# Two buffers for moments and normalised x, an earlier q and k on ScalarE, and MLP operands made one by one, in a fused attention and MLP kernel

### Which function is being tuned?

```python
def _attn_ref(q, k, v, g_q, g_k):                 # (4, 12, 448, 64) each
    rmsnorm = lambda x, g: x / np.sqrt(np.mean(x * x, -1, keepdims=True) + 1e-06) * g
    scores = 1.0 / np.sqrt(64) * rmsnorm(q, g_q) @ rmsnorm(k, g_k).transpose(0, 1, 3, 2)
    attn = np.exp(scores - scores.max(-1, keepdims=True))
    return attn / (attn.sum(-1, keepdims=True) + 1e-09) @ v

def _moe_ref(x, g_ln, w_ch1, w_ch2):              # x (4, 448, 768), w_ch1 (768, 3072)
    mu = x.mean(-1, keepdims=True)
    xn = (x - mu) / np.sqrt(((x - mu) ** 2).mean(-1, keepdims=True) + 1e-06) * g_ln
    return x + np.maximum(xn @ w_ch1, 0.0) @ w_ch2

def _moe2_ref(x, U, V, w_ch1, w_ch2):             # U (448, 32), V (32, 448)
    u = x + (x.transpose(0, 2, 1) @ U @ V).transpose(0, 2, 1)
    return u + np.maximum(u @ w_ch1, 0.0) @ w_ch2

def reference(...):                               # attention, then the two MLPs
    x = attn_out.transpose(0, 2, 1, 3).reshape(4, 448, 768)
    return _moe2_ref(_moe_ref(x, ...), ...)
```

### What does the change do?

The moments, their variance and `rstd` get two buffers, and so does the normalised x on its way to memory (`st_n`), with a semaphore each. ScalarE forms the high part of q at the end of step 1 of a pair in place of step 2, and that of k at the end of step 2 in place of the start of step 3. The 21 operands (7 for each of 3 columns) of stage 0 are made one in each of 21 steps of the attention that aren't the last of a pair, from step 65 on, and their 4 tiles are loaded and waited for singly. Some normalisations move to other steps. In the later stages the operands of two columns alternate and start sooner, and the mixing between the stages begins 6 products sooner. The core of the diff:

```diff
-    make_at = {}
-    for c, first in enumerate((66, 77, 88)):
-        for off in range(-2, 8):
-            make_at.setdefault(("step", first + off + off // 3), []).append((0, c, off))
+
+
+    MADE = ((P1, P3, P2, P5, P7, P6, P4), (P1, P7, P5, P3, P2, P6, P4))
+    load_made_at, sum_made_at, high_made_at, low_made_at = {}, {}, {}, {}
+    slots = [n for n in range(65, N) if n % NI != NI - 1][:7 * HC]
+    for c in range(HC):
+        at = slots[7 * c:7 * c + 7]
+        for k, n in zip(MADE[0], at):
+            high_made_at.setdefault(("step", n), []).append((0, c, k))
+            low_made_at.setdefault(("step", n + (n % NI == 2)), []).append((0, c, k))
+        for k, n in ((P5, at[1]), (P7, at[1]), (P6, at[2]), (P4, at[3])):
+            sum_made_at.setdefault(("step", n), []).append((0, c, k))
+        for tile in range(4):
+            n = 63 if c == 0 else slots[7 * c - 7 + (3, 4, 6, 5)[tile]] + 1
+            load_made_at.setdefault(("step", n), []).append((0, c, tile))
     for s in range(1, STAGES):
         first = number["M", s - 1, NJ - 1, 0]
-        for c in range(HC):
-            for off in range(-2, 8):
-                make_at.setdefault(("prod", first + (0, 3, 5)[c] + off), []).append((s, c, off))
-
-
-    MIX_FROM, MIX_STEP, ITEMS = 10, 22, 2 * HC
+        for c, ats in enumerate(((-5, -3, -1, 1, 2, 4, 6), (-4, -2, 0, 2, 3, 6, 10), (5, 7, 8, 8, 9, 10, 11))):
+            for k, n in zip(MADE[1], ats):
+                high_made_at.setdefault(("prod", first + n - 1), []).append((s, c, k))
+                low_made_at.setdefault(("prod", first + n), []).append((s, c, k))
+            for k, n in ((P5, ats[0]), (P7, ats[0]), (P6, ats[3]), (P4, ats[4])):
+                sum_made_at.setdefault(("prod", first + n), []).append((s, c, k))
+            for tile in range(4):
+                load_made_at.setdefault(("prod", first + (-10, -8, 2)[c]), []).append((s, c, tile))
+
+
+    MIX_FROM, MIX_STEP, ITEMS = 4, 22, 2 * HC
...
-        moments = sb("moments", [TP, NI, 2])
-        var4 = sb("var4", [TP, NI])
-        rstd4 = sb("rstd4", [TP, NI])
+        moments = sb("moments", [TP, 2, NI, 2])
+        var4 = sb("var4", [TP, 2, NI])
+        rstd4 = sb("rstd4", [TP, 2, NI])
...
+        st_n1 = sb("st_n1", [P, S], c=own)
         e_t = (e_t0, e_t1)
+        st_n = (st_n, st_n1)
...
-            XN_AT[4 * (PB * (b + 1) + 2) + ((0, 4, 8, 12, 16, 20), (0, 2, 4, 6, 8, 10), (0, 4, 8, 12, 14, 16))[b][c]] = t
+            XN_AT[4 * (PB * (b + 1) + 2) + ((0, 4, 8, 12, 16, 20), (0, 1, 4, 5, 8, 9), (0, 4, 8, 12, 13, 16))[b][c]] = t
...
-                def load_made(s, c):
-                    tiles = make_tiles(s, c)
-                    src = xnrm if s < 2 else xres
-                    b = 2 * (s % 2)
+                def load_made(s, c, n):
+                    b, cc = 2 * (s % 2) + n % 2, c + n // 2 * HC
                     if s == 0:
-                        sp.wait_ge(xn_out, 16 * (PB + HC + c + 1))
+                        u = PB * b + cc
+                        sp.wait_ge(xn_out[u % 2], 16 * (u // 2 + 1))
                         if c:
-                            sp.wait_ge(inlo_done[c - 1], made(0, P4))
+                            sp.wait_ge(inlo_done[c - 1], made(0, (P5, P7, P4, P6)[n]))
+                            sp.wait_ge(tin_done[c - 1], 4)
                     else:
+                        sp.wait_ge(inlo_done[c], made(s - 1, P4))
                         if s == 1:
-                            sp.wait_ge(xn_out, 16 * NP_)
+                            for i in range(2):
+                                sp.wait_ge(xn_out[i], 8 * NP_)
                         else:
-                            sp.wait_ge(mx_out, 32 * ITEMS * (s - 1))
-                            sp.wait_ge(inlo_done[c], made(s - 1, P4))
+                            sp.wait_ge(mx_out, 32 * (ITEMS * (s - 2) + HC * (n % 2) + cc // 2 + 1))
                         if c == 2:
                             sp.wait_ge(hlo_done, 4 * NG * s)
-                    for n, (bb, cc) in enumerate(((b, c), (b + 1, c), (b, c + HC), (b + 1, c + HC))):
-                        sp.dma_start(tiles[:, n], src[bb, cc]).then_inc(make_in[c], 16)
+                    sp.dma_start(make_tiles(s, c)[:, n], (xnrm if s < 2 else xres)[b, cc]).then_inc(make_in[c][n], 16)
...
-                                all_made(sp, prods[n][1] + 1)
...
-                    nc.gpsimd.tensor_tensor(rstd4[:], var4[:], m_half[:TP, :NI], ALU.pow).then_inc(rstd_done, 1)
-
-                def make_sums(s, c, off):
-                    n = 4 * s
+                    wait(pool, norm_done, PB * (b - 1))
+                    nc.gpsimd.tensor_tensor(rstd4[:, b % 2], var4[:, b % 2], m_half[:TP, :NI], ALU.pow).then_inc(rstd_done, 1)
+
+                def make_sum(s, c, k):
                     b11, b12, b21, b22 = (make_tiles(s, c)[:, x] for x in range(4))
-                    if off == 2:
-                        pool.wait_ge(make_in[c], 64 * (s + 1))
-                        pool.wait_ge(inlo_done[c], made(s, P1))
-                        nc.gpsimd.tensor_tensor(b11, b12, b11, ALU.subtract).then_inc(tin_done[c], 1)
-                        pool.wait_ge(tin_done[c], n + 1)
-                        nc.gpsimd.tensor_tensor(b12, b22, b12, ALU.subtract).then_inc(tin_done[c], 1)
-                    if off == 3:
-                        pool.wait_ge(tin_done[c], n + 2)
-                        pool.wait_ge(inlo_done[c], made(s, P3))
-                        nc.gpsimd.tensor_tensor(b22, b22, b11, ALU.subtract).then_inc(tin_done[c], 1)
-                    if off == 4:
-                        pool.wait_ge(tin_done[c], n + 3)
-                        pool.wait_ge(inlo_done[c], made(s, P2))
-                        nc.gpsimd.tensor_tensor(b21, b21, b22, ALU.subtract).then_inc(tin_done[c], 1)
+                    for n in {P5: (0, 1), P7: (3,), P6: (), P4: (2,)}[k]:
+                        pool.wait_ge(make_in[c][n], 16 * (s + 1))
+                    wait(pool, tin_done[c], 4 * s + SUMS.index(k))
+                    if k in (P5, P6, P4):
+                        pool.wait_ge(inlo_done[c], made(s, {P5: P1, P6: P3, P4: P2}[k]))
+                    out, in0, in1 = {P5: (b11, b12, b11), P7: (b12, b22, b12), P6: (b22, b22, b11),
+                                     P4: (b21, b21, b22)}[k]
+                    nc.gpsimd.tensor_tensor(out, in0, in1, ALU.subtract).then_inc(tin_done[c], 1)
...
-                            for u in (xn_pair(n + 1), xn_pair(n + 3)):
+                            for u in (xn_pair(n + 1), xn_pair(n + 2)):
...
-                def make_high(s, c, off):
-                    if not 0 <= off < 7:
-                        return
-                    k = MADE[off]
-                    if off == 0:
-                        act.wait_ge(make_in[c], 64 * (s + 1))
-                    if k in (P5, P7, P6, P4):
-                        act.wait_ge(tin_done[c], 4 * s + (P5, P7, P6, P4).index(k) + 1)
+                def make_high(s, c, k):
+                    if k in SUMS:
+                        act.wait_ge(tin_done[c], 4 * s + SUMS.index(k) + 1)
+                    else:
+                        act.wait_ge(make_in[c][{P1: 0, P2: 2, P3: 3}[k]], 16 * (s + 1))
...
-                        if i == 3 and t + 1 < NP_:
-                            k_high(t + 1)
                         if xt_pair(n - 1) is not None:
                             keep_x(xt_pair(n - 1))
                         if xn_pair(n - 1) is not None:
                             keep_norm(xn_pair(n - 1))
-                        for s, c, off in make_at.get((what, n), ()):
-                            make_high(s, c, off)
+                        for s, c, k in high_made_at.get((what, n), ()):
+                            make_high(s, c, k)
                         if 0 <= n - 1 < N:
                             copy_e(n - 1)
                         if n < N:
                             exponential(n)
+                        if i == 1 and t + 1 < NP_:
+                            q_high(t + 1)
                         if i == 2 and t + 1 < NP_:
-                            q_high(t + 1)
+                            k_high(t + 1)
...
-                    wait(dve, norm_done, PB * b)
+                    wait(dve, norm_done, PB * (b - 1))
                     for i in range(NI):
-                        last = nc.vector.bn_aggr(moments[:, i], stats[:, i].rearrange("p a c -> p (a c)"))
+                        last = nc.vector.bn_aggr(moments[:, b % 2, i], stats[:, i].rearrange("p a c -> p (a c)"))
                     last.then_inc(aggr_done, 1)
                     dve.wait_ge(aggr_done, b + 1)
-                    wait(dve, rstd_done, b)
-                    nc.vector.tensor_scalar(var4[:], moments[:, :, 1], 1e-6, None, ALU.add).then_inc(var_done, 1)
+                    wait(dve, rstd_done, b - 1)
```

(37 more changed lines are left out.)

### What does the profiler show before the change?

One profiled execution on the slowest core, in us unless ns is written; L12 is line 12 of the kernel. 1 busy time (PEld: TensorE's weight loads), 2 busy tenths in 40 slices (PEclk: granted clock), 3 DMA queues, 4 the chain that ended last, 5 costly groups with the idle time before them and its releaser, 6 DMA issues.

```text
span 1816.8 us, 27033 instructions
## 1 busy us (share of the span) xinstructions
PE 1772.3 (98%) x9972; PEld 1598.1 (88%) x9972; DVE 1121.1 (62%) x2088; ACT 683.0 (38%) x1588; POOL 495.3 (27%) x419
## 2 busy tenths in 40 slices
PE   9999999999999999999999998999999989999999
PEld 8888777878999999899998897998888979999998
DVE  5787655586555565865655568566545694555554
ACT  4666544465233322433222334333223242333221
POOL 5556664364111111411110115111111151011110
PEclk9999965588999999999999999999999999999999
DMA  3222221221221211432222214322222252212112
GB/s 110 65 79 78 72 87 57 72 77 66 66 88 63 70 53 53 164 135 89 73 73 73 73 62 160 138 73 74 71 73 73 78 182 91 70 53 70 46 59 79
DMA packets 54738, 149.28 MB, mean 82 GB/s; under 512 B 5984, under 2 KB 36832, under 8 KB 54608
## 3 DMA queue, kind: packets, MB, share of 16 engines
q1 hardware_dynamic: 54608, 147.55, 24.7%
HBM read 122.75 MB, written 24.77 MB: 81 GB/s over the span
## 4 chain that ended last, share of the span: by engine, by line
PE 87%; DVE 8%; POOL 2%; DMA 1%; issue 1%; ACT 1%; SPq 0%; DVEq 0%; ACTq 0%; POOLq 0%
PE mm_ps L706 35%; PE mm_ps L696 31%; PE mm_ps L663 9%; PE mm_ps L643 4%; PE sc_ps L651 4%; DVE in_lo L1012 3%; PE sc_ps L674 1%; POOL x_nat L586 1%; DVE acc L1052 1%; DVE w_lo L1003 1%; PE sc_ps L718 1%; POOL qk_sq L517 1%; PE mm_ps L743 1%; DMA xres<-xa 1%; DVE h_lo L1019 1%
## 5 line engine op out<-in xcount | busy, mean ns | idle before, releaser
L706 PE MATMUL mm_ps<-h_hi,w_hi 128*128 128x448 f32 x1152 | 424.0, 368 | 10.3 <-DVE w_lo L1003 9.7
L706 PE MATMUL mm_ps<-h_hi,w_lo 128*128 128x448 f32 x1152 | 421.6, 366 | 0.0
L706 PE MATMUL mm_ps<-h_lo,w_hi 128*128 128x448 f32 x1152 | 421.6, 366 | 0.0
L1052 DVE TENSOR_TENSOR acc<-mm_ps,acc 128x448 f32<-128x448 f32 x288 | 166.3, 619 | 364.1 <-PE mm_ps L706 364.1
L696 PE MATMUL mm_ps<-in_hi,w_hi 128*128 128x448 f32 x1008 | 372.1, 369 | 2.3 <-DVE w_lo L1003 1.2
L696 PE MATMUL mm_ps<-in_hi,w_lo 128*128 128x448 f32 x1008 | 368.5, 366 | 0.0
L696 PE MATMUL mm_ps<-in_lo,w_hi 128*128 128x448 f32 x1008 | 368.4, 365 | 0.0
L825 ACT ACTIVATE w_hi<-w_raw 128x256 fp32r<-128x256 f32 (+1 forms) x480 | 205.7, 452 | 212.8 <-PE mm_ps L706 187.7
L706 PEld LDWEIGHTS mm_ps<-h_hi,w_hi 128*128 128x128 f32 x1152 | 216.5, 188 | 29.8 <-DVE w_lo L1003 11.6
L706 PEld LDWEIGHTS mm_ps<-h_hi,w_lo 128*128 128x128 f32 x1152 | 216.7, 188 | 17.8
L706 PEld LDWEIGHTS mm_ps<-h_lo,w_hi 128*128 128x128 f32 x1152 | 216.8, 188 | 17.3
(11 more groups left out here) (104 smaller groups left out, 2040.1 us busy)
## 6 DMA issues: line engine op xcount, KB each, us to landing
w_raw<-in_w SPq DMA_DIRECT2D x96, 768.0 KB, 4.4
qk<-in_qkv SPq DMA_DIRECT2D x24, 448.0 KB, 3.8
acc<-xres SPq DMA_DIRECT2D x6, 1344.0 KB, 9.7
qt_raw<-in_q_t SPq DMA_DIRECT2D x24, 224.0 KB, 2.5
v<-in_qkv SPq DMA_DIRECT2D x24, 224.0 KB, 2.6
xnrm<-st_n SPq DMA_DIRECT2D x24, 224.0 KB, 1.9
xres<-acc SPq DMA_DIRECT2D x24, 224.0 KB, 2.2
xa<-xres SPq DMA_DIRECT2D x24, 224.0 KB, 2.7
```

What stands on the lines that cost most here:

```text
L706: last = nc.tensor.matmul(bank(q, b), w[a][:, c * P:(c + 1) * P], x[:, half, 2 * c + b], start=half == 0 and c == 0 and p == 0, stop=half ...
L1052: nc.vector.tensor_tensor(acc[:, b, d], bank(q, b), acc[:, b, d], ALU.add).then_inc(ev_done, 1)
```

### What were the times without the change?

| | |
|---|---|
| Time, median of 3 (lowest to highest) | 1830.38 us (1827.22 to 1836.04) |
| The profiled execution: its own time, its span | 1818.59 us, 1816.8 us |
| Busy TensorE matmul, weight load | 1772.3 us (98%), 1598.1 us (88%) |
| Busy VectorE, ScalarE, GpSimd | 1121.1 us (62%), 683.0 us (38%), 495.3 us (27%) |
| Mean granted clock of TensorE | 0.962; under 0.9 only in slices 6 to 10 of 40 (0.6, 0.5, 0.5, 0.8, 0.8) |
| Chain of waits that ended last, TensorE, VectorE, GpSimd | 87%, 8%, 2% |

### Did it help?

The kernel after takes 1750.63 us (median of 4, 1742.64 to 1761.51), against 1828.80 us of before in the same comparison (1812.04 to 1836.04).

What follows compares the result with a forecast made beforehand. TensorE was taken to bound the kernel, slowed by its granted clock in the attention. From 1830 us, 44 us for the attention and 2 us for the stage boundaries came off, giving 1784 us, range 1757 to 1818 us.

Steps and rivals of the forecast that it cites:

- the clock and waits of the attention: Attention, 182 to 430 us: waits drop TensorE's clock; two thirds of 66 us, 44 us, were expected back.
- the stage boundaries: Between stages TensorE waits 9.7 us for low parts of weights; operands spread and loaded sooner should save about 2 us.
- the slow stretch of the attention: 182 to 430 us, mean clock 0.73: about 66 us longer than the earlier 182 us with as many matmuls.
- the median of 1830 us: Time of the kernel before from which the forecast subtracted its savings of 44 and 2 us.
- the first wait: Aggregation of moments: VectorE sat 4.45 us until GpSimd had normalised, TensorE 3.4 us behind it; a second buffer removes it.
- q's high part sooner: Attention: GpSimd's low part of q and squares start ahead of VectorE's bias, easing six k_lo waits, 8.0 us in all.
- k's move alone: Attention: k's high part was already early enough, so moving it alone brings little; no size given.
- GpSimd's sums: Attention: operands made singly keep these out of each pair's last step, where normalisation and squares stand; no separate size.
- the way to 1842 us: Attention: GpSimd delays roots by two normalisations, new waits drop the clock as long; slower by over 0.5% had chance 0.05.

Runs made afterwards that it cites:

- the repeated one: The kernel after, unchanged, run again as the reference for three experiments: 1756.61 us, ratio 0.960 to before.

### Why was the prediction right in direction and short in size?

The main cause of the measured outcome is TensorE's granted clock in the second part of the attention. Behind short waits of TensorE, of about 1 to 3.4 us, stretches at 0.50 of the clock began that lasted up to 75 us before and up to 171 us in an experiment. The change left two waits of a microsecond or more of the seven in that part, and in the profiled executions the time at the lower clock fell from 136.5 to 27.3 us. One kernel profiled twice, with 99.0 and 27.3 us at the lower clock and spans of 1778.8 and 1749.2 us, gives the price, 0.41 us a microsecond, so the clock is 45 of the 67.6 us between the two spans. TensorE's idle time fell by 15 us beside it, and 8 us are not placed.

The mechanism that was forecast held, waits that drop the clock in the attention. What failed is the size, in three terms of about 11 us each: the clock and waits of the attention (44 us forecast, 54.7 us measured), the stage boundaries (2 us and 12.9 us), and the execution from which the gain was read, which was shorter than the usual one (10.6 us).

- **That the slow stretch of the attention, 66 us long beyond its full-clock length, is where the gain lies: right.** It gave 54.7 us, where two thirds, 44 us, had been expected. The time at the lower clock there fell from about 133 to 27.3 us, by four fifths.
- **That the stage boundaries between the MLPs give about 2 us: wrong, and the term most mis-sized.** Behind the first MLP product the kernel lost 12.9 us. Every wait at the three boundaries went: 9.7 us and 1.2 us for low parts of weights, and some 1.8 us beside them, less 3.8 us of new waits in the mixing that now starts sooner; one low-clock stretch of 3.4 us (1.4 us by the price above) went with them. That is 9.7 + 1.2 + 1.8 - 3.8 + 1.4 = 10.3 of the 12.9 us; the other 2.6 us are not placed. With the operands of the later stages back in their old order and places 4.4 us of it returned, at most 1.3 us in one wait where before had 3.2 us. The prediction took a fifth of the 9.7 us, gave no reason for that share, and all of them went. That they had one cause, operands that came late at a boundary, was not shown, since most did not return with the old order.
- **That a gain read from the profiled execution can be taken off the median of 1830 us: a size that was off.** The median itself was right (1828.8 us in the timed comparison). The rows came from an execution of 1818.6 us with a mean clock of 0.962, among the highest that before showed. Over 39 other executions it had 139 to 215 us of low clock, 177 us in the middle, so the usual execution had more to give back than the profiled one: 0.41 x (177 - 138) = 16 us. The timed difference, 78.2 us, is 10.6 us more than that of the spans. With 54.7 - 44 = 10.7 us of the attention and 12.9 - 2 = 10.9 us of the boundaries these 10.6 us make up the distance from 1784 to 1750.6 us, but for the 1.2 us between the two medians of before.
- **That the second buffer of moments takes the first wait away: right, and worth little alone.** VectorE's idle time of 4.45 us in front of the aggregation is gone. With one buffer put back the kernel after took 1765.0 us against 1756.6 us on the same chip. With the two buffers alone the kernel before had 161 us of low clock in place of 177 us.
- **That q's high part sooner frees the waits for k's low part: right for the first link, too simple for the rest.** The forecast was that GpSimd's squares would start ahead of VectorE's small bias and no longer draw it out. GpSimd's waits for q's high part fell from 107.1 to 9.9 us, TensorE's for k's low part from 8.0 to 3.6 us. But the bias is still drawn out: in the second part of the attention it took a microsecond or more 7 times before, up to 1.88 us, and 4 times after, up to 1.53 us. And the longest low stretch of before, 75.1 of 136.5 us, began where the bias took only 0.42 us and a normalised x was turned just before. With q and k put back into the kernel after, however, the time rose by 31 us. Its one trace, of the longest of five executions, shows a 2.96 us wait for a normalised x at the start of 170.7 us of low clock, so the earlier start serves all that GpSimd does in a pair and not the squares alone; which of these costs the usual execution most stays open. Whether k's move alone brings little was not tried.
- **That each part takes its own waits away: true of the waits, not of the time.** By the medians of all executions, the buffers took the kernel before to 0.993 of its time, q and k sooner to 0.993, and both together to 0.994. In low clock that is 161, 153 and 151 us, from 177 us. Put back one at a time in the kernel after, at 0.957, most of the parts cost more: q and k to 0.974, the attention's operands to 0.968, the turns of x to 0.967, the buffers to 0.961. The reading that fits the traces is that one wait that is left drops the clock, which then stays low over places where other waits were, so that most of the gain comes only with the last parts.
- **Two parts of the change were read too lightly.** Operands made one by one outside the last step of a pair keep an operand's low part from standing beside GpSimd's squares (1.67 us in place of 0.6 us), ahead of the copy that TensorE waits for; put back with their loads and sums, they cost 24 us. The prediction credited them with GpSimd's sums, which was not tested by itself. The normalised x turned in step 1 in place of step 2 of a pair no longer follows k's turn onto an occupied scratch bank; put back, TensorE waits 1.12 us and 1.16 us again, with the clock still at 1.00, and 1.71 us at the next such turn, where it falls; the kernel takes 1771.6 us, 15 us over after by the ratios. The prediction did not mention that part.
- **That two normalisations in one step delay the roots and start new waits as long as the old (the way to 1842 us): it happened in one place.** Not the normalisations but two roots, the first behind a wait of 5.35 us for VectorE, and three sums in a row on GpSimd held back the normalised k (`qk_sq` at 297.61 us), so that TensorE waited 2.65 us, and the only low stretch of the kernel after, 27.3 us, begins there. It cost 11 us by the price above. The same wait, 2.65 or 2.66 us, came back with the MLP operands, the turns of x and the buffers put back, with low stretches of 51.2, 27.3 and 27.3 us, so it is the first thing left to mend. In the kernel after:

```profile
289.88 3.21 POOL L538 TENSOR_TENSOR rs<-qk_ms,m_half 112x16 f32<-112x16 f32 x1 [5.35 <-DVE qk_ms L945]
293.06 1.00 POOL L555 TENSOR_TENSOR rstd<-var,m_half 112x4 f32<-112x4 f32 x1
294.04 3.61 POOL L566 TENSOR_TENSOR make<-make 128x448 f32<-128x448 f32 x3
297.61 1.04 POOL L543 TENSOR_TENSOR qk_sq<-qk,rs 112x512 f32<-112x512 f32 x1
```

What stays open: why a low stretch ends where it does. Stretches of 3 to 171 us were seen, in one of 99 us TensorE had no idle time to speak of, and the lengths differ between executions of the same kernel.

### What carries over to other kernels?

Where the granted clock is below 1.00 over a stretch, list TensorE's waits at its start; a wait of a microsecond may cost tens of microseconds behind it, and the waits have to go together, so testing one at a time on the kernel before can undersell each. Take the time of each execution together with its mean clock: the span less the price of the low clock told kernels 6 us apart that the medians of four could not. Two engines' operations in the same step of a pipeline, a GpSimd operation of 1.9 us beside a VectorE one that TensorE waits for, are worth moving a step apart even where both engines have time to spare.

### What did the runs show of the hardware?

- In the profiled executions of the two kernels, the repeated one and the eight experiments the attention has 27 stretches at 0.50. Each begins during a wait of TensorE of 0.94 to 3.35 us or at most 2.5 us after its end. All 18 waits of 1.40 us or more in the second part of the attention that came at 1.00 were followed by such a stretch, of those of 0.9 to 1.3 us only some.
- A wait of 0.62 us left the clock at 1.00, and one of 0.94 us at the same place in another execution of the same kernel was followed by 99.0 us at 0.50. A wait of 1.16 us in before, at 372.7 us, and one of 1.29 us in after, at 344.6 us, were followed by none. So the length of the last wait alone doesn't decide.
- At 0.50 TensorE can be busy, as the profile counts it, for the whole of 90 us (456 matmuls) and stay there.
- VectorE operations on two tensors in SBUF were stretched beside a GpSimd one until that ended or shortly after: the bias of 112 by 2 elements, 0.16 us alone, took 1.88 us beside squares of 1.88 us, and `in_lo` 1.67 us in place of 0.6 us, ending 0.5 us after the squares; the maxima, which read PSUM, kept their 1.09 us. The Trainium skill ("GPSIMD Engine Reference", section "Specifications") says that GpSimd shares its SBUF interfaces with VectorE and meets VectorE instructions with two SBUF inputs there; these rows agree.
